# Attention scan on one Trainium2 core: four elementwise sweeps of a batch move from VectorE to GpSimd, and five steps of the scan stand ahead of the keys

**Profiler page.** One profiled execution on the slowest core, in us unless ns is written; L12 is line 12 of the kernel. 1 busy time (PEld: TensorE's weight loads), 2 busy tenths in 40 slices (PEclk: granted clock), 3 DMA queues, 4 the chain that ended last, 5 costly groups with the idle time before them and its releaser, 6 DMA issues. The chain is left out here.

```text
span 882.4 us, 11988 instructions
## 1 busy us (share of the span) xinstructions
PE 672.7 (76%) x4130; PEld 606.4 (69%) x4131; DVE 705.1 (80%) x999; ACT 552.9 (63%) x860; POOL 319.4 (36%) x312
## 2 busy tenths in 40 slices
PE   0027358775857595697899999999999999999960
PEld 0017358664856594696699889889788888888850
DVE  3999997899899978564778798888788878888750
ACT  5151455365536334664889878978787987987830
POOL 0000006100720000001566557657556755765722
PEclk9999975868877898698999999999999999999995
DMA  8230410341005112452001100010100100010002
GB/s 267 107 144 1 161 54 10 134 108 71 19 19 126 55 27 58 167 198 74 1 1 36 37 1 12 26 37 1 37 36 0 36 36 0 0 36 2 0 36 77
DMA packets 50543, 49.58 MB, mean 56 GB/s; under 512 B 29744, under 2 KB 45104, under 8 KB 47920
## 3 DMA queue, kind: packets, MB, share of 16 engines
q1 hardware_dynamic: 38288, 43.28, 14.7%
q10 hardware_dynamic: 10560, 5.52, 2.2%
q0 software_dynamic: 1632, 0.01, 0.1%
HBM read 37.77 MB, written 15.79 MB: 61 GB/s over the span
## 5 line engine op out<-in xcount | busy, mean ns | idle before, releaser
L1442 POOL TENSOR_TENSOR quad<-quad,hsq 128x512 f32<-128x512 f32 x96 | 126.7, 1320 | 90.0 <-ACT hsq L1487 89.7
L1434 POOL TENSOR_TENSOR g_lo<-g,g_hi 128x512 fp32r<-128x512 f32 x96 | 124.5, 1297 | 70.1 <-ACT g_hi L1512 69.9
L1728 PE MATMUL pA<-w_out_hi,g_hi 128*128 128x394 f32 x384 | 132.8, 346 | 6.8 <-DVE rows L1602 4.6
L1730 PE MATMUL pA<-w_out_hi,g_lo 128*128 128x394 f32 x384 | 131.4, 342 | 0.0
L1729 PE MATMUL pA<-w_out_lo,g_hi 128*128 128x394 f32 x384 | 131.3, 342 | 0.0
L1582 DVE SCALAR_TENSOR_TENSOR num<-g,coef,pR 128x512 f32<-128x512 f32 x96 | 71.8, 748 | 73.5 <-ACT pR L1506 68.8
L1712 PE MATMUL pH<-xT_hi,w_in_hi 128*128 128x512 f32 x288 | 117.4, 408 | 8.1 <-DVE g L1592 4.8
L1714 PE MATMUL pH<-xT_hi,w_in_lo 128*128 128x512 f32 x288 | 116.2, 403 | 0.0
L1713 PE MATMUL pH<-xT_lo,w_in_hi 128*128 128x512 f32 x288 | 115.9, 403 | 0.0
L1486 ACT ACTIVATE quad<-pH,coef 128x512 f32<-128x512 f32 x96 | 65.3, 680 | 34.8 <-PE pH L1714 34.7
L1023 PE MATMUL pT<-ident,tilde 128*96 128x128 f32 x192 | 37.9, 364 | 59.9 <-DVE tilde L829 26.8
(11 more groups left out here) (189 smaller groups left out, 1545.2 us busy)
## 6 DMA issues: line engine op xcount, KB each, us to landing
qin<-in_q_dram SPq DMA_DIRECT2D x4, 1152.0 KB, 7.9
vt<-in_v_dram SPq DMA_DIRECT2D x24, 192.0 KB, 3.8
kin<-in_k_dram SPq DMA_DIRECT2D x4, 1152.0 KB, 5.1
x_cols<-xout ACTq DMA_DIRECT2D x48, 96.0 KB, 2.1
xT<-x_cols SPq DMA_DIRECT2D x6, 768.0 KB, 4.3
out_dram<-rows SPq DMA_DIRECT2D x6, 768.0 KB, 3.6
are<-in_a_re_dram SPq DMA_DIRECT2D x3, 1152.0 KB, 5.1
aim<-in_a_im_dram SPq DMA_DIRECT2D x3, 1152.0 KB, 7.6
```

The costliest lines, as they stand in the source:

```text
L1434: nc.gpsimd.tensor_tensor(g_lo[:, f % RG, :], g[:, f % RG, :], g_hi[:, f % RG, :].bitcast(f32), ALU.subtract).then_inc(g_split, 1)
L1442: nc.gpsimd.tensor_tensor(quad[:, t, :], quad[:, t, :], hsq[:, t, :], ALU.add).then_inc(quad_ready, 1)
L1728: T.matmul(pA[t][:, 0:W], g_hi[:, f % RG, ts], w_out_hi[:, f, :], start=(f == 0), stop=False)
L1730: last = T.matmul(pA[t][:, 0:W], g_lo[:, f % RG, ts], w_out_hi[:, f, :], start=False, stop=(f == NF - 1))
```

**Timings so far.**

- time, median of 3 runs: 887.76 us (885.87 to 887.98)
- the profiled execution: 884.22 us, span 882.4 us
- busy: VectorE (DVE): 705.1 us, 80%
- busy: TensorE (PE): 672.7 us, 76%
- busy: ScalarE (ACT): 552.9 us, 63%
- busy: GpSimd (POOL): 319.4 us, 36%
- first instruction of the stage after attention on GpSimd: 412.72 us

**Reference program.**

```python
def _attn_ref(q, k, v, a_re, a_im):
    mag = np.sqrt(a_re * a_re + a_im * a_im)
    scale = np.minimum(mag, 0.999) / (mag + 1e-06)
    a_re_n, a_im_n = (a_re * scale, a_im * scale)
    ...
    for t in range(S):
        ar, ai = (a_re_n[:, :, t, :, None], a_im_n[:, :, t, :, None])
        new_re = ar * S_re - ai * S_im
        new_im = ar * S_im + ai * S_re
        kv = np.einsum('bhd,bhe->bhde', k[:, :, t], v[:, :, t])
        S_re, S_im = (new_re + kv, new_im)
        y[:, :, t] = np.einsum('bhd,bhde->bhe', q[:, :, t], S_re)
```

**Patch.** For batches 1 to 3 GpSimd makes the sum of the squared gates (`magnitude`), the two products of gates and factor (`make_gates`), and, for batches 0 to 2, the sum of the squared running products (`norm`). ScalarE makes one factor of `scale` by an `Identity` activation. All carries between segments and blocks of batches 1 and 2 (`carry_in`) go from GpSimd to VectorE; GpSimd keeps their `join_segments`. VectorE makes five steps of the scan of batch i+2 ahead of `make_k` of batch i+1 (before: three) and two behind it. The keys of the last batch are made in two halves, and TensorE begins with the first half.

```diff
-        CARRY_IN = ("vector", "gpsimd", "gpsimd", "vector")
-        SCAN_CUT = 4
+        SCAN_CUT = 6
...
         @block.gpsimd
+            def magnitude(b, par):
+                u0, u1, u2 = gate_parts(par)
+                pool.wait_ge(squares_ready, b + 1)
+                T.tensor_tensor(u0, u0, u1, ALU.add).then_inc(sum_ready, 1)
+
+            def make_gates(b, par):
+                u0, u1, u2 = gate_parts(par)
+                pool.wait_ge(factor_ready, b)
+                T.tensor_tensor(u1, are[:, :, :], u0, ALU.mult)
+                T.tensor_tensor(u2, aim[:, :, :], u0, ALU.mult).then_inc(unit_ready, 1)
+
+            def norm(b):
+                pool.wait_ge(run_squared, b + 1)
+                T.tensor_tensor(t0, t0, t1, ALU.add).then_inc(norm_summed, 1)
+
             def step(i, par, follow, scan_follows):
                 chain.restart()
-                if follow and CARRY_IN[i + 1] == "gpsimd":
-                    carry_in(pool, T, chain, i + 1, 1 - par)
                 if scan_follows:
-                    join(i + 2, par)
+                    magnitude(i + 2, par)
+                if follow:
+                    join(i + 1, 1 - par)
+                if scan_follows:
+                    make_gates(i + 2, par)
+                    norm(i + 1)
 
             join(0, 0)
-            join(1, 1)
+            magnitude(1, 1)
+            make_gates(1, 1)
+            norm(0)
             batches(step)
...
         @block.scalar
                 chain.link(nc.scalar.activation(u1, u1, ACT.Exp, scale=-0.5, bias=consts["log_max"][:, 0:1]))
+                if half is None:
+                    nc.scalar.activation(t0, u1, ACT.Identity, scale=-EPS / MAG_MAX, bias=consts["unity"][:, 0:1])
                 nc.scalar.activation(u2, u1, ACT.Square, scale=1.0 / MAG_MAX).then_inc(done(rsqrt_ready, half), 1)
...
             def norm_inverse(b):
-                act.wait_ge(norm_ready, b + 1)
-                chain.link(nc.scalar.activation(t1, t0, ACT.Ln))
+                act.wait_ge(norm_summed, b + 1)
+                chain.link(nc.scalar.activation(t1, t0, ACT.Ln, bias=consts["tiny"][:, 0:1]))
...
-                    if scan_follows and c == 1:
-                        minus(i + 2, par)
                     if follow and c == 3:
                         norm_squares(i + 1, 1 - par)
+                    if scan_follows and c == 4:
+                        minus(i + 2, par)
...
         @block.vector
-                chain.link(V.tensor_scalar(u2, u1, -EPS / MAG_MAX, 1.0, ALU.mult, ALU.add))
-                chain.link(V.scalar_tensor_tensor(u0, u1, 1.0, u2, ALU.min, ALU.mult))
+                if half is None:
+                    V.scalar_tensor_tensor(u0, u1, 1.0, t0, ALU.min, ALU.mult).then_inc(factor_ready, 1)
+                else:
+                    (the two lines above)
...
             def norm(b):
-                dve.wait_ge(run_squared, b + 1)
-                chain.link(V.scalar_tensor_tensor(t0, t0, TINY, t1, ALU.max, ALU.add))
+                if b == B - 1:
+                    dve.wait_ge(run_squared, b + 1)
+                    V.tensor_tensor(t0, t0, t1, ALU.add).then_inc(norm_summed, 1)
+                dve.wait_ge(norm_summed, b + 1)
                 V.scalar_tensor_tensor(in_range[:, :], t0[:, J - 1, :], RANGE, in_range[:, :],
                                        ALU.is_ge, ALU.mult).then_inc(norm_ready, 1)
...
+            def make_k_in_halves(b, par):
+                factor = are[:, :, :]
+                ...
+                chain.link(V.tensor_tensor(factor, t0, t1, ALU.mult))
+                dve.wait_ge(k_loaded, (b + 1) * 16)
+                for half in range(2):
+                    part = span(half)
+                    (the other three operations of make_k, on this half)
...
             def step(i, par, follow, scan_follows):
-                if scan_follows:
-                    magnitude(i + 2, par)
                 mask(i, 0)
                 mask(i, 1)
...
                 if scan_follows:
                     rsqrt(i + 2, par)
+                    scale(i + 2, par)
                 mask(i, 2)
...
-                if scan_follows:
-                    scale(i + 2, par)
-                    make_gates(i + 2, par)
                 mask(i, 3)
                 if follow:
-                    if CARRY_IN[i + 1] == "vector":
-                        carry_in(dve, V, chain, i + 1, 1 - par)
+                    carry_in(dve, V, chain, i + 1, 1 - par)
                     apply_carry(i + 1, 1 - par)
...
                 mask(i, 5)
+                if scan_follows:
+                    scan(dve, V, chain, i + 2, par, 1, SCAN_CUT)
                 if follow:
                     norm(i + 1)
                 if scan_follows:
-                    scan(dve, V, chain, i + 2, par, 1, SCAN_CUT)
-                if follow:
                     make_k(i + 1, 1 - par)
+                elif follow:
+                    make_k_in_halves(i + 1, 1 - par)
                 if scan_follows:
                     scan(dve, V, chain, i + 2, par, SCAN_CUT, JB)
                     join_blocks(dve, V, chain, i + 2, par)
...
         @block.tensor
                     if g == NG:
+                        pe.wait_ge(*((k_ready, b + 1) if b < B - 1 else (done(k_ready, 0), 1)))
+                    if g == NG + NG // 2:
                         pe.wait_ge(k_ready, b + 1)
```

More of the change, by code:

```diff
@@ L30, in _constants @@
     log_max = sb("log_max", [P, 1])
+    unity = sb("unity", [P, 1])
+    tiny = sb("tiny", [P, 1])
     in_range = sb("in_range", [P, 48])
@@ L42, in _ @@
             nc.gpsimd.memset(log_max[:, :], LOG_MAX)
+            nc.gpsimd.memset(unity[:, :], 1.0)
+            nc.gpsimd.memset(tiny[:, :], TINY)
             nc.gpsimd.memset(in_range[:, :], 1.0)
@@ L51, in _ @@
                                     base=0, pattern=[[1, P]], channel_multiplier=-1).then_inc(ready, 1)
-    return dict(ident=ident, causal=causal, eps=eps, q_one=q_one, log_max=log_max,
+    return dict(ident=ident, causal=causal, eps=eps, q_one=q_one, log_max=log_max, unity=unity, tiny=tiny,
                 in_range=in_range, bad=bad, ready=ready, count=2, bad_ready=bad_ready)
@@ L390, in _attention_phase @@
         rsqrt_ready = sem("rsqrt_ready")
+        factor_ready = sem("factor_ready")
         unit_ready = sem("unit_ready")
@@ L403, in _attention_phase @@
         run_squared = sem("run_squared")
+        norm_summed = sem("norm_summed")
         norm_ready = sem("norm_ready")
@@ L427, in _attention_phase @@
         range_summed = sem("range_summed")
-        early = {s: sem(f"early_{n}") for n, s in dict(a_loaded=a_loaded, squares_ready=squares_ready, sum_ready=sum_ready,
+        early = {s: sem(f"early_{n}") for n, s in dict(a_loaded=a_loaded, k_ready=k_ready, squares_ready=squares_ready, sum_ready=sum_ready,
                                                        rsqrt_ready=rsqrt_ready, unit_ready=unit_ready).items()}
@@ L651, in rsqrt @@
                 act.wait_ge(done(sum_ready, half), b + 1)
-                chain.link(nc.scalar.activation(u1, u0, ACT.Ln))
+                if half is None:
+                    chain.link(nc.scalar.activation(u1, u0, ACT.Ln, bias=consts["tiny"][:, 0:1]))
+                else:
+                    chain.link(nc.scalar.activation(u1, u0, ACT.Ln))
                 chain.link(nc.scalar.activation(u1, u1, ACT.Exp, scale=-0.5, bias=consts["log_max"][:, 0:1]))
+                if half is None:
+                    nc.scalar.activation(t0, u1, ACT.Identity, scale=-EPS / MAG_MAX, bias=consts["unity"][:, 0:1])
                 nc.scalar.activation(u2, u1, ACT.Square, scale=1.0 / MAG_MAX).then_inc(done(rsqrt_ready, half), 1)
@@ L792, in scale @@
                 u0, u1, u2 = gate_parts(par, half)
-                chain.link(V.tensor_scalar(u2, u1, -EPS / MAG_MAX, 1.0, ALU.mult, ALU.add))
-                chain.link(V.scalar_tensor_tensor(u0, u1, 1.0, u2, ALU.min, ALU.mult))
+                if half is None:
+                    V.scalar_tensor_tensor(u0, u1, 1.0, t0, ALU.min, ALU.mult).then_inc(factor_ready, 1)
+                else:
+                    chain.link(V.tensor_scalar(u2, u1, -EPS / MAG_MAX, 1.0, ALU.mult, ALU.add))
+                    chain.link(V.scalar_tensor_tensor(u0, u1, 1.0, u2, ALU.min, ALU.mult))
             def make_gates(b, par, half=None):
@@ L821, in make_k @@
             def make_k(b, par):
+                dve.wait_ge(norm_ready, b + 1)
                 dve.wait_ge(norm_inverse_ready, b + 1)
@@ L830, in make_k @@
                                 unit[:, par, :, 1:3, :], ALU.mult).then_inc(k_ready, 1)
+            def make_k_in_halves(b, par):
+                factor = are[:, :, :]
+                dve.wait_ge(norm_ready, b + 1)
+                dve.wait_ge(norm_inverse_ready, b + 1)
+                chain.link(V.tensor_tensor(factor, t0, t1, ALU.mult))
+                dve.wait_ge(k_loaded, (b + 1) * 16)
+                for half in range(2):
```

(12 more changed lines are left out.)

**Predicted.** VectorE was taken to bound attention. Per batch gates +6.5, norm +3.3, chain +5.4 and L793 -1.4 made about 14 us, taken as 12 for three batches, less 4 for halves: +32 us, 920 us, range 885 to 942.

**Outcome.** Change in run time: +2.9%.

The changed kernel takes 912.01 us (911.15 to 912.58, 4 runs) beside 886.82 us before (882.88 to 887.98, 4 runs): ratio 1.0291, 95% interval 1.0257 to 1.0326. It is 25 us slower. The profiled execution took 911.15 us, with a span of 909.4 us.

A forecast was written before the change was run, and what follows sets the result against it.

The forecast's parts named there:

- the two engines hold each other up: Attention, VectorE and GpSimd on SBUF operands: whole instructions take turns, so a GpSimd sweep costs VectorE up to 5.8 us, not 2.56.
- VectorE bounds attention, "nearly without a gap": Attention: VectorE sets the time, its one regular wait being 4.20 us for ScalarE's logarithm and exponential before L786.
- A sweep on GpSimd takes 5.8 us: GpSimd in attention: one sweep of 2304 columns estimated by size from 1.21 us for 480 columns.
- Gates +6.5 us for each batch: Attention: the gate products on GpSimd fall into VectorE's application of the carries, 11.6 for 5.1 us.
- Norm +3.3 us: Attention, each batch: the sum of squared running products on GpSimd falls into VectorE's scan, 5.8 for 2.55 us.
- The chain ahead of the root +5.4 us: Attention, each batch: GpSimd's sum of squares and one more ScalarE pass of 2.13 us lengthen the chain VectorE waits for.
- The two scan steps ahead of the keys, "part of" 4.5 us: Attention: two scan steps of 4.5 us moved ahead of the keys delay the next squares by part of that.
- Halves -4 us: End of attention: making the last batch's keys in halves gives 4 us back.
- 12 us for each of three batches, less 4: Attention: about 14 us per batch taken as 12 for overlapping waits, less 4 for the last keys in halves: +32 us.
- The strongest way to the other side: Attention: GpSimd's sweeps mostly meet VectorE's waits and masks, VectorE keeps 2 to 3 us per batch: 877 us; faster 0.18.

**Why the prediction was right.**

The forecast was 920 us with 885 to 942; measured are 912.0 for 886.8, in the range and on the side forecast. What it said decides, that the two engines hold each other up, was right. Its sum came near partly by luck: the gates and the norm were priced too high, and the start of attention lost more than a batch was given.

**The two engines hold each other up: right, and the main cause.** Attention ends 28.6 us later than before. With the gates written by GpSimd's memsets at the same place, and nothing read, it ended 22.4 us earlier: so long VectorE stands still for GpSimd's two gate sweeps of three batches. The two operations of 0.65 us that stand beside those sweeps took up to 5.53 us. Moving the gates took only 15.3 us of work from VectorE, so that part of the change alone loses 7 us; putting them back on VectorE returned 7.0 us of attention and 9.3 of the time. Net of the work saved it weighs no more than the two parts of the chain below (6.0 and 8.4 us when put back alone). So the moved gates paid for nothing, and the later reciprocal root of the gates (below), which VectorE makes from ScalarE's logarithm and exponential, came on top. The Trainium skill, page SBUF — State Buffer, section Who interferes with whom, calls this an exclusive lock on shared ports, held for a whole instruction. The trace agrees: the held operations end 0.5 us behind the ends of sweeps, and don't run at a slower rate.

**VectorE bounds attention, "nearly without a gap": right on the whole.** Up to its first mask of the last batch it was busy for 324.7 of 376.0 us before; of the 51.3 idle, 10.9 were the wait ahead of the root and 10.3 one wait for the last batch's first scores.

**A sweep on GpSimd takes 5.8 us: too long.** Alone it took 5.06 to 5.08 us, beside 2.55 on VectorE. The 5.8 was 1.21 us of 480 columns, scaled by size; from these two lengths some 0.2 us of an instruction don't grow with its columns, an estimate, and the scaling took them 4.8 times. The Trainium skill, page GPSIMD Engine Reference, section 3.1, gives 4497 ns for 2048 columns; an estimate by that page is 5.06 us for 2304, which the trace bears out.

**Gates +6.5 us for each batch: too much.** It took both sweeps as time of VectorE. In the first two steps of attention VectorE was held 7.1 and 7.2 us, not 11.6, because about half of the first sweep ran beside masks, which read one operand from PSUM and weren't held (1.28 us for two). Less the 5.1 us saved, about 2 us are left for each step, and 4.5 at the start, where no mask stood there and it was held 9.6.

**Norm +3.3 us: too much.** The scan was held 3.6, 2.1 and 0.7 us, 6.3 in all, for 7.7 saved, so the holding alone makes no loss. Much of each sweep ran while VectorE waited or masked. The norm wasn't put back by itself, so what its move costs in all stays open.

**The chain ahead of the root +5.4 us: a little too much.** The slower sum and the extra pass of ScalarE made the way from the squares of the gates to the root 4.3 us longer (18.1 for 13.8). Putting sum and factor back on VectorE gave 6.0 us of attention and 8.7 of the time.

**The two scan steps ahead of the keys, "part of" 4.5 us: named, but without a size.** The later keys are copied later, ScalarE starts the next squares behind those copies, and the root hangs on the squares: in step 0 they began 1.3 us ahead of the end of VectorE's join of blocks instead of 4.7. That is 3.4 us of delay, nearly as much as the longer chain; with it VectorE's wait ahead of the root rose from 4.2 to 13.3 us in each of the two steps. Batch by batch this is a loop, so the delay comes again in the next step: with three steps ahead of the keys again, and nothing else changed, the root came 3.2 us earlier in step 0 and 6.4 in step 1. That gave 8.4 us of attention, the most of any part undone alone, and 7.2 of the time.

**Halves -4 us: right.** Alone, on the kernel before, they ended attention 4.6 us earlier.

**12 us for each of three batches, less 4: near in all, not in its parts.** The root of step 0 begins 18.1 us later than before (0.5 of it because that execution got going later), the step from there to the next root is 9.1 us longer, and the rest of attention 1.3, with the gain of the halves in it. Of the 9.1 us, undoing one part alone gave back 2.2 (gates), 2.3 (sum and factor) and 3.2 (scan steps), and all three together 8.5; the forecast had 6.5 for the gates and 3.3 for the norm.

**The strongest way to the other side**, that GpSimd's sweeps would meet only waits and masks, 877 us, failed on the gates. It was true of much of the norm and of half the first gate sweep in the two steps, which is why these cost less than forecast.

With gates, sum, factor and scan steps all undone attention ended 2.2 us after that of the kernel before, so these account for 26.4 of the 28.6 us. How the rest splits among the moved carries, for which the forecast's sum had no term, the norm and `minus`, the negated gates that ScalarE now makes later for the scan, wasn't tried; the scan's wait for `minus` (7.2 us for 1.2) is the largest trace of it.

**What to carry to other kernels.**

Before work moves from VectorE to GpSimd, look at what VectorE runs beside it: here an instruction with both operands in SBUF stood still until the GpSimd sweep was over, and the time was hidden in its duration, not in a wait. Compare durations of equal instructions to find it. Place such sweeps beside operations like the masks here, which read PSUM and kept their speed, or beside true waits. And where engines pass a batch round in a loop, price a reordering by the loop: 4.5 us of scan that only "move" ahead of the keys came back as squares 3.4 us later in each step.

**What the runs showed of the hardware.**

- Being held isn't limited to operations with two operands. In the changed kernel a copy of 128x96 took 4.94 us beside a gate sweep at the start (0.21 elsewhere), and a scaling of 128x240 took 5.05 us beside the sum (0.31).
- Which engine goes next isn't fixed. In the changed kernel one VectorE operation slipped between the two gate sweeps; with the sum back on VectorE the same operation, begun 1.8 us into the first sweep, waited for both (8.79 us).
- Memsets on GpSimd left VectorE's two-operand operations alone (0.65 us), but a copy of 128x96 beside one took 2.15 us (0.21 elsewhere). VectorE in step 1 of the kernel whose gates were memsets:

```profile
252.32 0.65 DVE L530 TENSOR_TENSOR t<-seg_carry,unit 128x480 f32<-128x480 f32 x1
253.00 2.15 DVE L531 COPY unit<-seg_carry 128x96 f32<-128x96 f32 x1
```
